# Weight-scale factors of the expert stage gathered once a quarter, and expert registers of the w1 copies kept

## The diff under test

VectorE loads the expert of a slot for a w1 copy only the first time that it meets the slot, and keeps the register for later quarters; SyncE does the same for the copies by DMA. `add` reads no expert: a new tile `sback` holds one factor for each slot. It is made once a quarter by two VectorE operations over 31 x 8 elements (a multiplication of the 8 factors with a mask `slot_is`, and a sum over the experts). The mask is made once. For it the slots' experts have to be known on all partitions, so the transposition that brought them to one partition becomes a matmul that brings them to all 128.

```diff
--- before.py
+++ after.py
@@ -153,6 +153,10 @@
         mx2 = words(2 * 512).rearrange("p (a n) -> p a n", a=2)
         squared = words(DM)
         assert top[0] <= low + 2 * WB
+        slot_is = cst16[:, 0:NSLOT * E].rearrange("p (s e) -> p s e", e=E)
+        slot_back = cst16[:, NSLOT * E:3 * NSLOT * E].bitcast(fp32).rearrange("p (s e) -> p s e", e=E)
+        assert 3 * NSLOT * E <= 6 * P
+        sback = betaT[:, 108:108 + 2 * NSLOT].rearrange("p (a s) -> p a s", a=2)
         mss = betaT[:, 40:40 + NM]
         mtot = betaT[:, 52:57]
         mhalf = betaT[:, 57:62].bitcast(i32)
@@ -721,11 +725,15 @@
                         sp.dma_start(x_sorted[a * P:z * P, :].rearrange("(s p) d -> p s d", p=P),
                                      zrow.unsqueeze(1).to_broadcast([P, z - a, DM])).then_inc(zero_in, 16)
 
+            expert_of = {}
+
             def copy_w1(n):
 
                 qq = n // NSLOT
                 w = wbuf[:, qq % 2, :].bitcast(fp16)
-                e = sp.value_load(eid[0:1, n % NSLOT:n % NSLOT + 1], min_val=0, max_val=E - 1)
+                if n % NSLOT not in expert_of:
+                    expert_of[n % NSLOT] = sp.value_load(eid[0:1, n % NSLOT:n % NSLOT + 1], min_val=0, max_val=E - 1)
+                e = expert_of[n % NSLOT]
                 sp.wait_ge(wlow_ok, 2 * NP * (qq + 1))
                 sp.wait_ge(h_mm, n - 2)
                 sp.dma_start(copy_of_w1(n), w[:, bass.ds(e * (4 * PC), 2 * PC)]).then_inc(ws_in[n % 3], 16)
@@ -1282,11 +1290,15 @@
                 nc.vector.scalar_tensor_tensor(hT[:, n % 2, 1, :], psum[:, n % 2, 0:FQ], 0.0, hT[:, n % 2, 0, :],
                                                ALU.max, ALU.subtract).then_inc(h_ok, 1)
 
+            expert_of = {}
+
             def copy_w1(n):
 
                 qq = n // NSLOT
                 w = wbuf[:, qq % 2, :].bitcast(fp16)
-                e = dve.value_load(eid[0:1, n % NSLOT:n % NSLOT + 1], min_val=0, max_val=E - 1)
+                if n % NSLOT not in expert_of:
+                    expert_of[n % NSLOT] = dve.value_load(eid[0:1, n % NSLOT:n % NSLOT + 1], min_val=0, max_val=E - 1)
+                e = expert_of[n % NSLOT]
                 dve.wait_ge(wlow_ok, 2 * NP * (qq + 1))
                 need(dve, h_mm, n - 2)
                 nc.vector.tensor_copy(copy_of_w1(n), w[:, bass.ds(e * (4 * PC), 2 * PC)]).then_inc(ws_ok, 1)
@@ -1294,14 +1306,22 @@
             def add(n):
 
                 qq, s = n // NSLOT, n % NSLOT
-                e = dve.value_load(eid[0:1, s:s + 1], min_val=0, max_val=E - 1)
                 dve.wait_ge(ym_mm, n + 1)
-                back = wback[qq % 2][:, bass.ds(e, 1)]
+                dve.wait_ge(gate_ok, 6 + 2 * qq)
+                back = sback[:, qq % 2, s:s + 1]
                 y = psum[:, 4 + n % 2, 0:DM]
                 if qq == 0:
                     nc.vector.tensor_scalar(acc[:, s, :], y, back, None, ALU.mult).then_inc(acc_ok, 1)
                 else:
                     nc.vector.scalar_tensor_tensor(acc[:, s, :], y, back, acc[:, s, :], ALU.mult, ALU.add).then_inc(acc_ok, 1)
+
+            def slot_backs(qq):
+
+                dve.wait_ge(gate_ok, 4 + 2 * qq)
+                dve.wait_ge(wscale_ok, 16 * (qq + 1))
+                nc.vector.tensor_tensor(slot_back, slot_is, wback[qq % 2].unsqueeze(1).to_broadcast([P, NSLOT, E]), ALU.mult).then_inc(gate_ok, 1)
+                dve.wait_ge(gate_ok, 5 + 2 * qq)
+                nc.vector.tensor_reduce(sback[:, qq % 2, :], slot_back, axis=AX.X, op=ALU.add).then_inc(gate_ok, 1)
 
             def m2_scales():
 
@@ -1365,6 +1385,9 @@
             copy_w1(1)
             columns(0)
             columns(1)
+            nc.vector.scalar_tensor_tensor(slot_is, psum[:, YB, 0:NSLOT].unsqueeze(2).to_broadcast([P, NSLOT, E]), float(-E),
+                                           iota_e.unsqueeze(1).to_broadcast([P, NSLOT, E]), ALU.add, ALU.is_equal).then_inc(gate_ok, 1)
+            slot_backs(0)
             for qq in range(NQ):
                 for s in range(NSLOT):
                     n = qq * NSLOT + s
@@ -1380,6 +1403,8 @@
                             weight_scales(qq + 1, b)
                         for i in split_in(s):
                             split_low(qq + 1, i)
+                        if s == NSLOT - 1:
+                            slot_backs(qq + 1)
                     else:
                         if s == M2_SCALED:
                             m2_scales()
@@ -1629,7 +1654,7 @@
                 last.then_inc(st_mm, 1)
 
             pe.wait_ge(end_ok, 2)
-            nc.tensor.transpose(psum[0:1, YB, 0:P], slot_e, id32[:, :]).then_inc(eid_mm, 1)
+            nc.tensor.matmul(psum[:, YB, 0:NSLOT], slot_e.to_broadcast([P, P]), id32[:, 0:NSLOT], start=True, stop=True).then_inc(eid_mm, 1)
             columns(0)
             columns(1)
             pe.wait_ge(eid_ok, 1)
```

## The program it belongs to

```python
# attention: a delta-rule recurrence over 768 steps, for 4 batches x 8 heads of width 48
y[:, :, t] = einsum(q_t, state); state += beta_t * outer(k_t, v_t - state k_t)
# mixture of experts: 3072 tokens of width 384, 8 experts, hidden width 1024
e_idx = argmax(x @ w_gate + modality_bias[modality_id])
for e in range(8):
    h = maximum(x[e_idx == e] @ w1[e], 0)
    out[e_idx == e] = gate_w * (h @ w2[e])
# second stage, dense
h = maximum(maximum(x @ w1, x @ w2), x @ w3); return h @ w_out
```

## Where the time went without the edit

| | |
|---|---|
| median of three runs | 1000.86 us (1000.01 to 1005.04) |
| span of the profiled execution (its own time) | 1001.7 us |
| PE busy | 898.0 us, 90% |
| DVE busy | 679.6 us, 68% |
| ACT busy | 485.6 us, 48% |
| PE matmuls of `hidden`, L1654 | x2232, 146.6 us busy |
| PE matmuls of `output`, L1667 | x744, 141.5 us busy |
| DVE `add` of quarters 2 to 4, L1304 | x93, 615 ns each |
| DVE `copy_w1`, L1292 | x62, idle before 18.5 us |

### Profiler output for the unedited kernel

How to read it: one execution, slowest core, us unless ns; L and a number is a source line. 1 busy time by engine, 2 the same in 40 slices (tenths; PEclk the granted TensorE clock), 3 DMA queues, 4 the chain that set the end, 5 groups by cost and what they waited for, 6 DMA issues and landing times.

```text
span 1001.7 us, 29008 instructions
## 1 busy us (share of the span) xinstructions
PE 898.0 (90%) x10418; PEld 668.0 (67%) x10418; DVE 679.6 (68%) x1658; ACT 485.6 (48%) x1080; POOL 266.5 (27%) x647
## 2 busy tenths in 40 slices
PE   3387999898999898289999999998999999999998
PEld 2276888888898888177777777776545455454544
DVE  5866989798897887778988979877732333333231
ACT  3344677565665655447737648355523232323212
POOL 2624656767777653200000000000101011010000
PEclk9568999899999999689999999999999999999999
DMA  9499787587566550188438357397302010110000
GB/s 187 60 208 257 185 211 151 121 154 136 102 98 133 94 113 18 56 292 278 159 110 269 145 169 274 124 277 285 100 1 64 7 58 22 43 40 23 24 9 31
DMA packets 259699, 127.38 MB, mean 127 GB/s; under 512 B 182992, under 2 KB 248016, under 8 KB 259568
## 3 DMA queue, kind: packets, MB, share of 16 engines
q1 hardware_dynamic: 181264, 73.12, 28.4%
q10 hardware_dynamic: 75232, 43.07, 16.2%
q0 software_dynamic: 3072, 9.44, 2.9%
HBM read 69.63 MB, written 31.59 MB: 101 GB/s over the span
## 4 chain that ended last, share of the span: by engine, by line
PE 54%; DVE 16%; POOL 11%; issue 7%; DMA 4%; DVEq 3%; ACT 3%; SPq 2%; ACTq 0%; POOLq 0%
PE psum L1719 21%; PE psum L1738 7%; PE psum L1654 6%; PE psum L1667 5%; POOL arena L558 3%; POOL arena L555 3%; DVE arena L1211 3%; DVE arena L1149 2%; DVE arena L1292 2%; DMA arena<-keys_of 2%; PE psum L1466 1%; DVE arena L1282 1%; DVE arena L1304 1%; PE psum L1478 1%; PE psum L1533 1%
## 5 line engine op out<-in xcount | busy, mean ns | idle before, releaser
L1719 PE MATMUL psum<-arena 128*128 128x512 f16 x972 | 212.4, 379 | 0.4 <-DVE arena L1355 0.4
L1719 PEld LDWEIGHTS psum<-arena 128*128 128x128 f16 x972 | 95.0, 98 | 112.5 <-DVE arena L1355 0.8
L1654 PE MATMUL psum<-arena 128*128 128x128 f16 x2232 | 146.6, 220 | 11.1 <-DVE arena L1277 3.6
L1654 PEld LDWEIGHTS psum<-arena 128*128 128x128 f16 x2232 | 133.0, 99 | 30.8 <-issue 9.1
L1667 PE MATMUL psum<-arena 128*128 x744 | 141.5, 326 | 3.4 <-DVE arena L1282 3.1
L816 POOL DMA_INDIRECT arena<-y_sorted,arena x24 | 22.8, 949 | 455.6 <-PE psum L1654 282.2
L1403 DVE SCALAR_TENSOR_TENSOR arena<-psum,arena 128x512 f32<-128x512 f32 x36 | 27.0, 751 | 141.7 <-PE psum L1719 141.7
L1667 PEld LDWEIGHTS psum<-arena 128*128 128x128 f16 x744 | 68.3, 98 | 36.4 <-issue 5.6
L1009 ACT ACTIVATE arena<-psum 128x256 f16<-128x256 f32 x124 | 47.3, 381 | 89.2 <-PE psum L1654 88.9
L883 ACT ACTIVATE arena<-psum 128x256 f16<-128x256 f32 x144 | 52.1, 380 | 77.6 <-PE psum L1492 77.2
L1211 DVE SCALAR_TENSOR_TENSOR arena<-arena 128x384 f16<-128x384 f32 x128 | 74.7, 625 | 5.7 <-ACT arena L840 3.4
(11 more groups left out here) (236 smaller groups left out, 1812.4 us busy)
## 6 DMA issues: line engine op xcount, KB each, us to landing
arena<-arena SPq DMA_DIRECT2D x62, 384.0 KB, 3.4
arena<-in_moe_w_dram ACTq DMA_DIRECT2D x57, 384.0 KB, 4.1
arena<-inverses SPq DMA_DIRECT2D x24, 512.0 KB, 6.9
keys_of<-arena SPq DMA_DIRECT2D x48, 128.0 KB, 2.7
arena<-in_moe_w_dram SPq DMA_DIRECT2D x16, 384.0 KB, 5.7
y_sorted<-arena ACTq DMA_DIRECT2D x31, 192.0 KB, 3.4
x_sorted<-arena SPq DMA_DIRECT2D x7, 768.0 KB, 7.6
arena<-in_k_dram SPq DMA_DIRECT2D x24, 192.0 KB, 4.4
```

Of the source, the lines that this page charges most:

```text
L1654: last = nc.tensor.matmul(psum[:, n % 2, fc * P:fc * P + P], w1[:, at:at + P], xT16[:, s, y, kc * P:kc * P + P], start=(i == 0), stop=(i = ...
L1719: last = nc.tensor.matmul(psum[:, 2 + 3 * (f % 2) + m, :], up_weight(w, m, kc, f), x16[:, par, kc, x, :], start=(i == 0), stop=(i == len(t ...
```

## Timing with the edit

New time over old: 0.9938, so faster.

| | before | after |
|---|---|---|
| median, 12 runs each | 1002.06 us (998.54 to 1007.11) | 997.0 us (994.36 to 1001.46) |
| ratio | | 0.9938, 95% interval 0.992 to 0.9956 |
| span of the profiled execution | 1001.7 us | 995.5 us |
| PE busy | 898.0 us | 898.6 us |
| DVE busy | 679.6 us | 681.9 us |

The account below looks back on a forecast made before the run. TensorE was taken to bound most of the expert stage, at 1.98 us a step, with VectorE nearly level in the first quarter. Gains of 2 + 1.5 - 0.2, about 3.3 us, gave 997.5 us, between 993.5 and 1001.

Parts of the forecast that it names:

- TensorE's waits on VectorE bound the gain: Expert stage: what reaches the end is bounded by TensorE's waits on VectorE, 6.7 us together without the stage's first wait.
- The first quarter: First quarter of the expert stage: VectorE fully loaded, so loads saved in some of 31 steps give back perhaps 2 us.
- The waits for a copy of w1: Turns of the quarters: three TensorE waits of up to 1 us, behind loads of 1.1 us; 1.5 us counted as gain.
- The price of a load: VectorE's additions in the expert stage: a load that shows, with the sequencer behind, costs about 0.2 us.
- The new operations: Stage start and quarters' last steps: nine small VectorE operations, about 0.3 us each, mostly hidden, costing 0.2 us in all.
- The way to the other side: Turns of the quarters: longer address computation from kept registers, or the gather delaying hidden_low, about 1 us each: 1003 us.

## Looking back

### Why the prediction was right, and which of its terms were mis-sized

The main cause of the gain of 6.2 us (ratio 0.9938, 95% interval 0.992 to 0.9956) is that VectorE's instruction sequencer no longer loads registers in every step of the expert stage. Such a load holds it for about 0.305 us, and up to 1.1 us at times, and with the arithmetic and the check behind it for 0.52 us; what follows in the stream is not handed to the engine meanwhile (one load of 880 ns between `hidden_low` and an addition left VectorE idle for 0.92 us). The numbers that show the cause: with the registers of the w1 copies kept, on VectorE and SyncE, and nothing else changed, the kernel took 1000.17 against 1003.76 us, 3.7 us less (1.4 to 5.9); with the change made to the additions alone, the copies loading as before, it took 998.42 us, by the ratio 6.8 us less (4.3 to 9.3), so that the additions' part brings the whole gain within its interval. And with one useless load more in each addition of the kernel before, it took 1042.41 us, 37 us more by the ratio.

**The forecast time.** 997.5 us was forecast, in a range of 993.5 to 1001, and 997.0 us measured. The forecast gain of 3.3 us was about half of the measured one. That the time was met to 0.5 us is in part luck: the forecast started from 1000.86 us, and the kernel before stood at 1002.06 us in the larger set of runs. That it would be faster by over 0.5% got a chance of 0.24; the measured ratio lies beyond that bound, its interval on both sides of it.

**That TensorE's waits on VectorE bound the gain.** This bound, 6.7 us summed from TensorE's idle gaps (4.1 for `hidden_low` and the transposed rows, 2.6 for the copies of w1), held for its size: the expert stage became 4.4 to 5.4 us shorter in the profiles. The match is luck. The waits for `hidden_low` and the transposed rows, 4.1 us in the lines of the forecast and 4.4 us with one that it left out, were still 4.0 us after the change; the 2.6 us for the copies went. Of the 5.4 us by which the stage became shorter against the first profile, another 1.9 us are waits for copies of w1 by DMA, and the rest shows in no line of TensorE's waits.

**The first quarter: 2 us forecast, none measured.** It took 77.79 and 77.64 us in two profiles before and 78.12 us after. The prediction said that VectorE is fully loaded there and that a saved load therefore gives time back. The record shows the one load in a step of this quarter hidden: VectorE has long operations queued, and its sequencer is ahead. The waits of TensorE for `hidden_low` there come from the operations themselves (2.4 us in the quarter before as after). The room is not without limit: with a load more in each addition of the kernel before, the quarter took 83.75 us. The prediction also put all 4.1 us of the waits into this quarter; 0.7 us of them stood in the fourth.

**The waits for a copy of w1, said to stand at the turns of the quarters: 1.5 us forecast, the size about right, the place wrong.** TensorE waited 2.6 and 3.0 us for VectorE's copy of w1 in two profiles of the kernel before and has no such wait after. The three waits of the first profile end at 537.1, 602.2 and 659.5 us, while the quarters turn at 511.5, 576.9 and 642.4 us: two stand some twelve steps into their quarter, the third eight steps into the fourth. That loads of 1.1 us precede the first two is right. The second and third quarter together became 1.2 to 1.4 us shorter.

**The fourth quarter: not in the forecast, and most of the gain.** It took 67.07 and 66.05 us before and 62.58 us after. I had listed TensorE's idle gaps alone, and in this quarter they came to 0.6 us for the copy and 0.7 us for `hidden_low`. Of the difference about 1 us belongs to a late copy by DMA that a second profile of the kernel before did not have. Against that second profile 3.5 us are left, in two kinds of steps. In the first 12, 1.6 us: there a step had two loads, one between `hidden_low` and the addition and one between the addition and the copy of w1, and either part of the change alone brings 1.1 to 2.0 us. In the last 8, 1.2 us: VectorE copies no w1 there, is busy for 86% of the time, and has only the addition's load, but that load shows. These 8 steps took 18.28 to 18.74 us in the four profiles in which the additions load once, one useless load put back into the changed kernel among them, and 17.49 us in both profiles in which they don't. TensorE's wait of 0.7 us for `hidden_low` in these steps is 0.2 us without the loads. The other 0.6 us lie between. In the whole stage VectorE was idle for 34.3 us ahead of the additions of the later quarters and the copies, and is now for 3.9 us.

**The price of a load.** I had taken 0.2 us for one that shows, from an addition that began 0.12 us after `hidden_low` ended in the first quarter. That reading was wrong: in the changed kernel, where no load stands between the two, the addition begins 0.14 us after it in the same way. Nor is there a fixed price; it depends on the room that is left in the step. The change with one useless load put back into each addition kept 4.6 us of gain (2.3 to 6.9), and its stage was 1.1 us longer for 124 loads, 9 ns each on average; two profiles of one kernel differ by as much, but 0.8 us of it lay in the last 8 steps. With two put back it was 28.2 us longer, and the kernel 22 us slower than the one before. One load more in each addition of the kernel before, a second or a third one in its step, cost 0.30 us each. The change's two parts are alternatives for the same reason: the kept registers alone gave 3.7 us (1.4 to 5.9), the additions alone 6.8 us (4.3 to 9.3), both 6.2 us (4.4 to 8.0). The reading that fits this is that, in the steps with a copy, the kernel before stood just at the edge of what a step of 1.98 us holds, and either part took it off that edge. In its second and third quarter the longest of the copies' loads took 1123 and 1140 ns, and TensorE waited once for 1.0 us in each; with the additions' loads gone, but not the copies', the longest of the latter took 547 ns and no such wait was left. Why single loads take so long was not tried.

The Trainium skill, on the page "Advanced Engine Details and Errata", section "Sequencer Loop", says that instructions for the engine are pushed into a queue in which they wait for their semaphores, while control instructions run in the sequencer itself. The traces here fit with that: the first quarter, with long operations queued, was no longer with the loads than without them, and elsewhere VectorE stood idle, 0.92 us at most in the first profile, ahead of the addition behind a load. The Trainium skill's page "DMA: Bandwidth & Descriptors", section "Latency and other measured facts", gives about 600 ns as the floor of a register load. Here the measurement decides: the load alone took 297 ns at the least and 304 in the median, and 0.52 us with the arithmetic and the check behind it (304 + 190 + 23 ns).

**The new operations: 0.2 us in all forecast, not seen in the end.** They take 0.41 to 0.42 us and not 0.3, and the first three do fall into VectorE's idle time: the first `hidden_low` still waits 0.95 us for ScalarE behind them. The later pairs made the last step of a quarter 0.24 to 0.34 us longer, and the step behind it was shorter by 0.35 us or more.

**The way to the other side** (1 us lost at each turn of a quarter by the gather or by kept registers, 1003 us) did not happen: the second and third quarter became shorter.

What stays open is the split between the load and the address that the addition took from it. Where the additions' load matters most clearly, in the last 8 steps, a load without the address cost 0.8 us (18.28 against 17.49), and the three profiles with the address lie another 0.2 to 0.5 us higher. For the whole kernel no run takes the two apart. The kept registers alone left a stage of 272.83 us and the change with a useless load put back 271.40 us; both have the same loads, and only the first has the address. The times of the two (0.9963 and 0.9954) can't be told apart, and 1.8 us of TensorE's waiting for a copy by DMA stood in the first of these profiles.

### What to carry to other kernels

A register load in an engine's stream cost nothing here where the sequencer had run ahead of the engine, as in the first quarter, and showed where it had not. How busy the engine is doesn't tell the two apart: in the first quarter VectorE was busy for 88% of the time and a load was hidden, in the last eight steps of the stage for 86% and it showed. The sign is idle time ahead of the operation behind the load, for "issue" or for an engine that was done long ago; look for it step by step. A short distance between two operations is a sign only if it is gone without the load: 0.12 us was not one. Values that don't change from round to round are loaded once, or turned into data by one gather, as here. Before pricing one load, count how many stand in a step and what covers each: the first of a step cost 9 ns on average here, hardly more than nothing, one on top of those that were there 220 ns (from one to two in each addition of the changed kernel) or 300 ns (in the kernel before). And a sum of the bounding engine's listed waits can hit the size of a gain and miss where it comes from.

### What the hardware showed that I had not expected

A load of one register from SBUF by VectorE's sequencer has a median of 304 ns, but single ones took 1140 and 1055 ns in the kernel before, and 1161 to 1301 ns in the one with a load more. In SyncE's stream the longest took 1637 ns, with a median of 270. The position may count as well as the number: two loads ahead of the addition put 0.79 to 1.31 us between the starts of `hidden_low` and the addition, while one ahead of the addition and one behind it left steps of 1.98 us mostly undisturbed in the second and third quarter.
